# Strassen's scheme for the projection up of seven of nine tiles in a float32 attention and two-stage feed-forward kernel

## The diff under test

Tiles 0 and 1 stay as they were. From tile 2 on, the projection up takes two neighbouring column blocks and the two halves of a tile's tokens at a time. It makes seven products of 128 rows by 256 columns, each of six matmuls, in the two banks of the projection up in turn. ScalarE and VectorE copy or add each product out of its bank into `h32`, and the ELU, its rounding and its split then run once for a pair of blocks. VectorE makes four sums of the tile's input, ScalarE and VectorE round and split seven operands for each tile. GpSimd prepares 16 more weight pieces, and the prepared weights come back from scratch memory for every pair of every tile through a ring of two slots. The projection down of pair q - 1 follows the products of pair q. In the diff's names, hi and lo weights of the first stage lie in two tiles instead of one, and the second stage's tiles are placed anew.

```diff
+    PLAIN_TILES = 2
+    UP_PAIRS = FB1 // 2
+    UP_RING = 2
+    TS = TOK // 2
...
+        up_op = at_room("up_op", [P, NOPS, 2, KH, TS], 0, F32R)
+        up_sum = at_room("up_sum", [P, 4, KH, TS], 7168)
+        up_ring = at_room("up_ring", [P, UP_RING, KH, 2, NOPS, P], 9216, F32R)
+        h32 = at_room("h32", [P, 2, TOK], 32768)
+        g32 = at_room("g32", [P, 2, TOK], 33792)
+        g_hi = [at_room("g_hi0", [P, 2, TOK], 34816, F32R), at_room("g_hi1", [P, 2, TOK], 45056, F32R)]
+        g_lo = [at_room("g_lo0", [P, 2, TOK], 35840, F32R), at_room("g_lo1", [P, 2, TOK], 46080, F32R)]
+        up_first = at_room("up_first", [P, TS], 47104)
+        up_u2 = at_room("up_u2", [P, TS], 47360)
+        up_u3 = at_room("up_u3", [P, TS], 47616)
...
+        def up_op_source(j):
+            def x_part(half_k, half_t):
+                return stage[:, KH * half_k:KH * (half_k + 1), TS * half_t:TS * (half_t + 1)]
+            return (x_part(0, 0), up_sum[:, 2, :, :], x_part(1, 0), up_sum[:, 1, :, :], up_sum[:, 0, :, :], up_sum[:, 3, :, :],
+                    x_part(1, 1))[j]
+        def up_product(q, j):
+            return bank[UP_BANK + (q + j) % 2][:, 0:TS]
...
+            for tile, counts in enumerate(((0, 0, 0, 2, 3), (1, 1, 2, 2, 2), (1, 1, 2, 2, 2), (1, 1, 1, 2, 2),
+                                           (0, 1, 1, 2, 2), (0, 1, 1, 2, 2), (0, 1, 1, 2, 2)), start=1):
                 for g in range(GROUPS):
                     load_qkv(tile + 1, [g])
-                    if g > 0:
-                        prepare(tile - 1, g - 1)
+                    for n in itertools.islice(pieces, counts[g]):
+                        prepare(n)
                 store_y(tile - 1)
-                prepare(tile - 1, 3)
-                prepare(tile - 1, 4)
-            for tile in range(FP + 1, TILES - 1):
-                load_qkv(tile + 1, range(GROUPS))
-                store_y(tile - 1)
+                for n in itertools.islice(pieces, counts[GROUPS]):
+                    prepare(n)
...
+            def load_up_ring(q):
+                act.dma_start(up_ring[:, q % UP_RING, :, :, :, :].rearrange("p k w o c -> p (k w o c)").bitcast(F32),
+                              up_scratch[q, :, :]).then_inc(up_ring_loaded[q % UP_RING], 16)
+            def round_up_op(tile, j):
+                act.wait_ge(up_t_ready, 3 * (tile - PLAIN_TILES) + 3)
+                nc.scalar.activation(up_op[:, j, 0, :, :], up_op_source(j), ACT.Copy).then_inc(up_op_hi_ready, 1)
...
+            def up_tile(tile, first=False, last=False):
+                for q in range(UP_PAIRS):
+                    n = up_pair(tile, q)
+                    next_ops = q == UP_PAIRS - 1 and not last
+                    if first and q == 0:
+                        act.wait_ge(g_lo_ready, FB1 * tile)
+                    act.wait_ge(up_product_done, NOPS * n + 1)
+                    nc.scalar.activation(up_first[:, :], up_product(q, 0), ACT.Copy).then_inc(up_act_read, 1)
+                    if not (last and q == UP_PAIRS - 1):
+                        if first:
+                            act.wait_ge(prep_stored, 16 * 2 * min(q + 2, UP_PAIRS))
+                        load_up_ring((q + 1) % UP_PAIRS)
+                    if next_ops:
+                        for j in range(2):
+                            act.wait_ge(up_product_done, NOPS * n + j + 1)
+                            round_up_op(tile + 1, j)
+                    act.wait_ge(up_product_done, NOPS * n + 3)
+                    nc.scalar.activation(h32[:, 0, 0:TS], up_product(q, 2), ACT.Copy).then_inc(up_act_read, 1)
+                    if q in UP_P_AT and not last:
+                        copy_probs_T(tile + 1, UP_P_AT[q], left(ATTN_DUO))
+                    if next_ops:
+                        for j in range(2, NOPS):
+                            act.wait_ge(up_product_done, NOPS * n + j + 1)
+                            round_up_op(tile + 1, j)
+                    act.wait_ge(up_act_read, 2 * n + 2)
+                    act.wait_ge(up_dve_read, 5 * n + 5)
+                    wait(act, pair_lo_ready, n)
+                    nc.scalar.activation(g32[:, :, :], h32[:, :, :], ACT.Relu, scale=-1.0).then_inc(relu_done, 1)
+                    act.wait_ge(relu_done, n + 1)
+                    nc.scalar.activation(g32[:, :, :], g32[:, :, :], ACT.Exp, scale=-1.0).then_inc(exp_ready, 1)
+                    if q in UP_S_AT and not last:
+                        exp_scores(tile + 1, UP_S_AT[q])
+                    if q in UP_O_AT and not last:
+                        if UP_O_AT[q] == 0:
+                            act.wait_ge(y_stored, 16 * tile)
+                        stage_x(tile + 1, UP_O_AT[q], right(ATTN_DUO))
...
+                    wait(act, pair_done, n - 1)
+                    act.wait_ge(g32_ready, n + 1)
+                    nc.scalar.activation(g_hi[q % 2][:, :, :], g32[:, :, :], ACT.Copy).then_inc(pair_hi_ready, 1)
+                    if q == 0:
+                        if first:
+                            act.wait_ge(y_done, FB1 * tile)
+                        else:
+                            act.wait_ge(pair_done, n)
+                        for kt in range(KT // 2):
+                            nc.scalar.activation(stage[:, kt, :], bank[kt][:, :], ACT.Copy).then_inc(y_evac, 1)
...
+            def make_up_sums(tile):
+                k = 3 * (tile - PLAIN_TILES)
+                x11_12 = stage[:, 0:KH, :].rearrange("p k (h s) -> p h k s", h=2)
+                x12_22 = stage[:, :, TS:].rearrange("p (h k) s -> p h k s", h=2)
+                nc.vector.tensor_tensor(up_sum[:, 0:2, :, :], x12_22, x11_12, ALU.subtract).then_inc(up_t_ready, 1)
+                dve.wait_ge(up_t_ready, k + 1)
+                nc.vector.tensor_tensor(up_sum[:, 2, :, :], stage[:, KH:, TS:], up_sum[:, 0, :, :], ALU.subtract).then_inc(up_t_ready, 1)
...
+            def up_tile(tile, first=False, last=False):
+                for q in range(UP_PAIRS):
+                    n = up_pair(tile, q)
+                    next_ops = q == UP_PAIRS - 1 and not last
+                    if not (first and q == 0):
+                        split_pair(n - 1, (q - 1) % UP_PAIRS)
+                    dve.wait_ge(up_act_read, 2 * n + 1)
+                    add_up_product(up_u2[:, :], up_first, n, q, 1)
+                    if next_ops:
+                        split_up_op(tile + 1, 0)
+                    add_up_product(up_u3[:, :], up_first, n, q, 3)
+                    if next_ops:
+                        split_up_op(tile + 1, 1)
+                    dve.wait_ge(up_dve_read, 5 * n + 2)
+                    add_up_product(h32[:, 1, TS:], up_u3, n, q, 4)
+                    add_up_product(h32[:, 1, 0:TS], up_first, n, q, 5)
+                    add_up_product(h32[:, 0, TS:], up_u2, n, q, 6)
+                    if next_ops:
+                        for j in range(2, 5):
+                            split_up_op(tile + 1, j)
+                    if q in UP_S_AT and not last:
+                        shift_scores(tile + 1, UP_S_AT[q], left(ATTN_DUO))
+                    make_pair(n)
+                    if q in UP_S_AT and not last:
+                        normalise(tile + 1, UP_S_AT[q])
+                    if next_ops:
+                        for j in range(5, NOPS):
+                            split_up_op(tile + 1, j)
+                    if q == UP_PAIRS - 2 and not last:
+                        dve.wait_ge(x_staged, GROUPS * (tile + 1))
+                        make_up_sums(tile + 1)
+                    if q == 0:
+                        if first:
+                            dve.wait_ge(y_done, FB1 * tile)
+                        else:
+                            dve.wait_ge(pair_done, n)
+                        for kt in range(KT // 2, KT):
+                            nc.vector.tensor_copy(stage[:, kt, :], bank[kt][:, :]).then_inc(y_evac, 1)
+                if last:
+                    split_pair(up_pair(tile, UP_PAIRS - 1), UP_PAIRS - 1)
...
+            def make_up_product(tile, q, j, first):
+                n = up_pair(tile, q)
+                if first and q == 0 and j < 2:
+                    pe.wait_ge(g_ready, FB1 * tile - 1 + j)
+                elif j < 2:
+                    pe.wait_ge(up_dve_read, 5 * (n - 1) + UP_DVE_READ[j + 5])
+                elif j - 2 in UP_ACT_READ:
+                    pe.wait_ge(up_act_read, 2 * n + UP_ACT_READ[j - 2])
+                else:
+                    pe.wait_ge(up_dve_read, 5 * n + UP_DVE_READ[j - 2])
+                if j == 0:
+                    pe.wait_ge(up_ring_loaded[q % UP_RING], 16 * (UP_PAIRS // UP_RING * (tile - PLAIN_TILES) + q // UP_RING + 1))
+                if q == 0:
+                    pe.wait_ge(up_op_lo_ready, NOPS * (tile - PLAIN_TILES) + j + 1)
+                for k in range(KH):
+                    w_parts, x_parts = up_ring[:, q % UP_RING, k, :, W_OP[j], :], up_op[:, j, :, k, :]
```

(163 more changed lines are left out.)

135 lines of the change are left out of this document (85 added, 50 removed).

## The program it belongs to

```python
scores = 1/sqrt(64) * q_c @ k_c.T            # chunks of 64 tokens, 8 heads, 8 batches
attn = exp(scores - max) / (sum + 1e-9)
x = attn @ v_c                               # -> (4608, 512)

h = x @ w_in                                 # first stage, up: (512, 2048)
g = where(h > 0, h, exp(minimum(h, 0)) - 1)
x = g @ w_out                                # first stage, down: (2048, 512)

gate = sigmoid(x @ w_gate)                   # second stage: (512, 1536)
out = (gate * (x @ w_val)) @ moe2_w_out      # (1536, 512)
```

## The kernel as it stood

| | before |
|---|---|
| median of 3 runs | 1700.62 us (1700.54 to 1701.06) |
| profiled execution, its own time | 1700.63 us |
| its span in the profile | 1698.8 us |
| PE busy | 1683.0 us (99%) |
| PE weight loads (PEld) busy | 1472.6 us (87%) |
| VectorE (DVE) busy | 819.2 us (48%) |
| ScalarE (ACT) busy | 505.6 us (30%) |
| GpSimd (POOL) busy | 306.8 us (18%) |
| HBM traffic over the span | 142 GB/s |
| chain that ended last | PE 98% (L770 64%, L857 31%), DVE 1% |
| granted TensorE clock | 1.00 |

### One profiled run, no edit

The page is one execution under the profiler, slowest core; times in us unless marked ns, Lnnn a source line. Parts: engine busy times, 40 slices in busy tenths (PEclk is TensorE's granted clock), DMA queues, the critical chain, the costliest instruction groups (busy, mean ns, idle before and its releaser), DMA issues.

```text
span 1698.8 us, 26246 instructions
## 1 busy us (share of the span) xinstructions
PE 1683.0 (99%) x10248; PEld 1472.6 (87%) x10248; DVE 819.2 (48%) x1368; ACT 505.6 (30%) x885; POOL 306.8 (18%) x244
## 2 busy tenths in 40 slices
PE   7999999999999999999999999999999999999999
PEld 6888888888888888888889999999999999999998
DVE  6456555655555464544344434444434444344434
ACT  4433332333332332323331232232232224123222
POOL 4343222322223220001111021020011002102000
PEclk9999999999999999999999999999999999999999
DMA  9124333332323231001276455445446444543541
GB/s 359 32 94 155 116 120 105 119 108 101 120 99 119 97 127 36 25 0 62 87 270 244 145 197 211 162 172 218 173 145 233 173 160 183 206 172 142 199 173 37
DMA packets 42097, 241.86 MB, mean 142 GB/s; under 512 B 4032, under 2 KB 4032, under 8 KB 30656
## 3 DMA queue, kind: packets, MB, share of 16 engines
q1 hardware_dynamic: 41472, 240.14, 39.0%
q10 hardware_dynamic: 576, 1.05, 0.2%
HBM read 193.99 MB, written 47.19 MB: 142 GB/s over the span
## 4 chain that ended last, share of the span: by engine, by line
PE 98%; DVE 1%; ACT 0%; DMA 0%; issue 0%; DVEq 0%
PE banks L770 64%; PE banks L857 31%; PE banks L751 1%; PE banks L731 1%; PE banks L738 1%; DMA qk_in<-in_qk 0%; PE banks L792 0%; DVE probs L570 0%; DVE rowsum L563 0%; ACT expd L385 0%; DVE rowsum_eps L565 0%; DVE expd L557 0%; DVE rowmax L555 0%; ACT x_hi L512 0%; DVE value L621 0%
## 5 line engine op out<-in xcount | busy, mean ns | idle before, releaser
L857 PE MATMUL banks<-x_op,ring 128*128 128x384 f32 x3024 | 540.1, 336 | 0.6 <-ACT first_product L456 0.5
L857 PEld LDWEIGHTS banks<-x_op,ring 128*128 128x128 f32 x3024 | 528.5, 188 | 8.5 <-ACT first_product L456 1.1
L770 PE MATMUL banks<-act_hi,weights 128*128 128x512 f32 x1152 | 358.4, 392 | 0.0
L770 PE MATMUL banks<-x_hi,weights 128*128 128x512 f32 x1136 | 354.8, 393 | 0.7 <-DVE act L601 0.7
L770 PE MATMUL banks<-wo,a_ring 128*128 128x512 f32 x1296 | 308.0, 391 | 0.0
L770 PEld LDWEIGHTS banks<-wo,a_ring 128*128 128x128 f32 x1296 | 242.3, 188 | 48.0
L770 PEld LDWEIGHTS banks<-act_hi,weights 128*128 128x128 f32 x1152 | 213.9, 188 | 43.2
L615 DVE TENSOR_TENSOR u<-first_product,banks 128x384 f32<-128x384 f32 x144 | 79.8, 554 | 355.7 <-PE banks L857 354.5
L770 PEld LDWEIGHTS banks<-x_hi,weights 128*128 128x128 f32 x1136 | 210.0, 188 | 45.6 <-DVE act L601 0.9
L770 PE MATMUL banks<-act_lo,weights 128*128 128x512 f32 x576 | 224.6, 390 | 0.0
L770 PE MATMUL banks<-x_lo,weights 128*128 128x512 f32 x568 | 221.6, 390 | 0.0
(11 more groups left out here) (63 smaller groups left out, 1042.8 us busy)
## 6 DMA issues: line engine op xcount, KB each, us to landing
ring<-gv_scratch SPq DMA_DIRECT2D x72, 1792.0 KB, 7.3
gv_scratch<-prep_parts SPq DMA_DIRECT2D x24, 896.0 KB, 4.3
qk_in<-in_qk SPq DMA_DIRECT2D x36, 512.0 KB, 5.1
y_scratch<-stage SPq DMA_DIRECT2D x9, 1024.0 KB, 5.0
y_in<-y_scratch SPq DMA_DIRECT2D x6, 1536.0 KB, 6.8
raw<-in_w SPq DMA_DIRECT2D x16, 512.0 KB, 12.9
v_rows<-in_v SPq DMA_DIRECT2D x32, 256.0 KB, 2.7
out<-z_rows SPq DMA_DIRECT2D x5, 1536.0 KB, 11.2
```

The lines of the kernel that those rows point to most:

```text
L770: last = nc.tensor.matmul(dst, stationary, moving, start=start and j == 0, stop=stop and j == 2)
L857: last = nc.tensor.matmul(dst, w_parts[:, a, :], x_parts[:, b, :], start=BEGINS[j] and k == 0 and i == 0, stop=k == KH - 1 and i == 2, ski ...
```

## On the chip

Slower: a run takes 2.0% more time than it did.

The changed kernel took 1733.9 us, median of four runs (1729.2 to 1738.1), against 1700.63 us before. The ratio is 1.0195, with a 95% interval of 1.0183 to 1.0208: it is slower by 33 us. The profiled execution was the quickest of the four, 1729.20 us with a span of 1727.4 us.

What follows compares the result with a forecast made beforehand. TensorE was taken to bound the first stage: 1700.6 us less 22 saved in matmuls plus 13 of waits (3 bank loop, 10 tiles) gave 1692, called 1690 for possible overlap, between 1677 and 1704.

Steps and rivals of the forecast that it cites:

- What bounds the kernel: First stage: TensorE bounds it, its chain 98% PE; the change pays what it takes from TensorE's stream, less new waits.
- The saving in matmuls: Projection up: 5.04 us instead of 5.44 for two column blocks, saving 0.40 us a pair, 22 us over seven tiles.
- The bank loop: Projection up's two product banks: each must be read within a product's 0.72 us; just fits, 3 us allowed over 56 pairs.
- the strongest way to a slower kernel: Two product banks: 0.1 us lost at each of 392 products, 39 us, giving about 1718 us; no separate chance given.
- The tile's end: VectorE in each tile: operand sums, output copies and rounding delay the pairs' bank reads; 1.5 us a tile, 10 us allowed.
- The sum: Whole kernel: 1700.6 - 22 + 13 = 1692 us, said as 1690 because part of the waits may overlap.

## Afterwards

### Why the prediction was wrong

Forecast were 1690 us, between 1677 and 1704; measured were 1733.9. The main cause: TensorE now waits for the queues of the other engines longer than the shorter matmul stream saves. Its time without work rose from 15.8 to 45.8 us. With 14 of the 16 new weight pieces left out the kernel took 10.2 us less (1723.7 us). With, besides, the next tile's operands not made anew and the copies out of the output banks cut to one column, it took 18.0 us less again (1705.7 us). Together these steps took away 28 of the 33 us.

- **What bounds the kernel: right.** TensorE bounds the first stage, and the change pays by what leaves its stream less the new waits.
- **The saving in matmuls: right in kind, a little too large.** It was said that 42 matmuls of 256 columns would take 5.04 us instead of 5.44. A pair of column blocks that waits for nothing took 5.13 us. That is 0.31 us a pair and 17 us over 56 pairs, not 22. A whole tile without waits bears this out: with all the steps above left out, tile 7 took 92.18 us where a tile took 94.68 before, 2.50 us less or 0.31 for each of eight pairs.
- **The bank loop: right.** It was said that reading a bank just fits into a product's 0.72 us, at a cost of some 3 us. VectorE's additions out of a bank took 0.42 us, forecast were 0.43, and the undisturbed pairs bear the rest out: 5.13 us is 0.733 us a product. The 39 us put down to this loop as the strongest way to a slower kernel did not come; the kernel was slower for other reasons.
- **The tile's end: right in mechanism, too small.** Operand sums, rounding and copies stand in order ahead of bank reads, and 1.5 us a tile was allowed, 10 us. In the changed trace, the last pair of tile 4, the first of tile 5 and its second take 5.95, 5.72 and 6.14 us, together 2.4 us above 5.13 each, and the six tile ends cost 15 us in all. Leaving the operands and the copies out, on top of the 14 pieces, was worth 18.0 us; that is more, since in the trace with the pieces alone left out the ends had grown to 20 us. So a tile of the changed kernel takes 94.39 us where it took 94.68: in the steady part the saving is eaten almost whole.
- **The sum: here it failed.** "1700.6 - 22 + 13" has only costs that return with every pair or tile. It put what comes once at nothing, and the changed trace shows some 30 us of it. Against 5.13 us for a pair, the first pair of tile 2 took 12.56 us (the new operands stand in VectorE's queue ahead of the last ELU), the second 7.71 and the seventh 16.35 (ScalarE waited for the store of the sixteenth piece). The block behind the seventh took 0.9 us more, part of it at half the clock. One pair of the last tile took 8.52 us, as ScalarE waited for the second stage's sums, and the second stage waited 3.6 us for its ring. The start took 1.3 us more. With 17 us saved and 15 lost at the tile ends this makes 28 us, and the profiled execution was 28.6 us slower than that of the kernel before.
- **The sixteen pieces were not weighed at all.** The forecast named neither GpSimd nor the queue of SyncE. Each new weight piece holds that queue, from which SyncE issues transfers, some 10 us from load to store (in the changed trace loads at 250.09 and 262.89 us, their stores at 259.58 and 273.64 us), and the queue also stores the tiles and loads q, k and v. Starting two pieces earlier left the time at 1733.9 us: the wait for the sixteenth piece went, and the late store of a tile took its place. So this earlier start did not help and fewer pieces did. Whether all of the 10.2 us lies in the queue, or part of it in GpSimd's work on the pieces, the runs do not tell apart.

What stays open: with all of this left out the kernel was still 5 us above the kernel before. The matmuls' saving should put it below, and the trace shows the waits that come once in its place (10.11 us for tile 2's first pair, 7.28 for its second, 3.8 us for the ring); no run took them away by themselves.

The price of tile 2's start is not fixed, though, for it hangs on GpSimd. In the changed trace an operand's split on VectorE ran beside a subtraction of a weight piece on GpSimd:

```profile
211.24 2.45 POOL L416 TENSOR_TENSOR prep_parts<-prep_raw,prep_parts 128x896 fp32r<-128x896 f32 x1
211.63 2.61 DVE L732 TENSOR_TENSOR up_op<-stage,up_op 128x512 fp32r<-128x512 f32 x1
...
217.30 1.53 PE L1067 MATMUL banks<-up_op,up_ring 128*128 128x256 f32 x6 [3.74 <-DVE act L756]
```

The mean granted clock was 0.57 from that start to the pair's end at 225.24 us. With two pieces started earlier, no subtraction ran there: the same split took 0.69 us, the clock stayed at 1.00, and the first two pairs took 6.54 and 5.96 us instead of 12.56 and 7.71. That run was no faster in all, because late stores held up the fourth pairs of tiles 2 to 4 instead.

### What to carry to other kernels

Where an engine is busy 99% of the time, a saving in its stream is only worth what the waits leave, so list the waits that come once (the first use, the preparation, the last tile, the hand-over to the next stage) as terms of the sum beside those that return. For work added to an idle engine, look also at the queue that feeds it: a queue that waits for each piece delays everything behind it. And where an engine reads a small ring of banks in order, an operation put between two reads can hold up the engine that fills the banks, even if the reader is busy only half of the time.

### What the runs showed of the hardware

The ELU's last operation on VectorE, on `g` and `h`, took 1.23 us in the median, but 2.41 us where it began while a GpSimd subtraction was running. From the timeline with 14 of the 16 new weight pieces left out, at the end of tile 2:

```profile
297.44 2.12 POOL L415 TENSOR_TENSOR prep_parts<-prep_raw,prep_parts 128x896 fp32r<-128x896 f32 x1
...
298.23 2.41 DVE L775 SCALAR_TENSOR_TENSOR g<-g,h 128x1024 f32<-128x1024 f32 x1 [2.27 <-ACT g L554]
...
304.75 3.40 PE L1066 MATMUL banks<-up_op,up_ring 128*128 128x256 f32 x24 [1.62 <-DVE up_u L766]
```

The 1.2 us lost there pass through the sums, the split and the first addition, and TensorE waits 1.62 us instead of 0.40. This is how fewer pieces still lengthened the waits at the tiles' ends: it depends on where a piece falls. The Trainium skill, "SBUF — State Buffer", section "SBUF: two separate sides", says that VectorE and GpSimd share a port pair as an exclusive lock, which a VectorE operation with two SBUF inputs takes too, and that the one that comes second is blocked. The trace agrees: 2.41 us instead of 1.23, and the operation ends 1.1 us after the GpSimd one, a little less than its own 1.23.

A pause of 9 us on TensorE cost more than itself. The granted clock was 1.00 up to the pause at 294.6 us, and from 300 us, within the pause, it was 0.50, 1.2 GHz. It stayed there from the restart at 303.76 us until past 309 us and was 1.00 again from 310 us; the pair's last 18 matmuls took 4.01 us there, where a pair without waits spends an estimated 2.2 on them (18/42 of 5.13), and the projection down behind them took 0.9 us more than its like.
